# Attention before two MLPs: TensorE takes the attention steps in pairs, and small work changes engines

**Profiler page.** The page is one execution under the profiler, slowest core; times in us unless marked ns, Lnnn a source line. Parts: engine busy times, 40 slices in busy tenths (PEclk is TensorE's granted clock), DMA queues, the critical chain, the costliest instruction groups (busy, mean ns, idle before and its releaser), DMA issues.

```text
span 488.8 us, 8176 instructions
## 1 busy us (share of the span) xinstructions
PE 480.9 (98%) x3128; PEld 409.8 (84%) x3128; DVE 260.1 (53%) x690; ACT 144.0 (29%) x367; POOL 182.9 (37%) x256
## 2 busy tenths in 40 slices
PE   8999999999999999999999999999999999999997
PEld 7778787888998988989888888888888888888885
DVE  7989985687756767653344334333433343334330
ACT  4878773343233242431111111121111112111111
POOL 4689996999930041030999960000000000000000
PEclk9999999999999999999999999999999999999999
DMA  7998561310000005422000000020000002000002
GB/s 190 261 229 226 157 202 49 110 64 1 1 1 0 2 0 176 168 69 104 1 0 1 1 1 0 0 87 0 1 0 1 0 1 79 9 1 1 0 1 86
DMA packets 17209, 27.89 MB, mean 57 GB/s; under 512 B 1488, under 2 KB 8208, under 8 KB 17168
## 3 DMA queue, kind: packets, MB, share of 16 engines
q1 hardware_dynamic: 16352, 26.95, 17.9%
q10 hardware_dynamic: 816, 0.39, 0.3%
HBM read 24.20 MB, written 3.15 MB: 56 GB/s over the span
## 4 chain that ended last, share of the span: by engine, by line
PE 91%; POOL 4%; DVE 2%; ACT 1%; issue 1%; DVEq 0%; POOLq 0%; ACTq 0%
PE bank L680 27%; PE bank L697 27%; PE bank L576 14%; PE bank L603 14%; PE bank L534 3%; PE bank L517 3%; PE bank L588 2%; PE bank L500 2%; POOL pr L422 2%; ACT pr L729 1%; POOL xl L383 1%; POOL wil L383 1%; DVE den L1043 0%; DVE sb L1035 0%; DVE bias L1025 0%
## 5 line engine op out<-in xcount | busy, mean ns | idle before, releaser
L1194 DVE TENSOR_SCALAR gw<-bank,acol 128x512 f32<-128x512 f32 x48 | 36.0, 750 | 143.2 <-PE bank L680 142.8
L890 ACT ACTIVATE gh<-gw 128x512 fp32r<-128x512 f32 x48 | 30.2, 632 | 209.9 <-PE bank L697 206.9
L680 PE MATMUL bank<-xh,w1h 128*128 128x512 f32 x192 | 75.0, 391 | 0.0
L680 PE MATMUL bank<-xh,w1l 128*128 128x512 f32 x192 | 74.7, 389 | 0.0
L680 PE MATMUL bank<-xl,w1h 128*128 128x512 f32 x192 | 74.7, 389 | 0.0
L697 PE MATMUL bank<-w2h,gh 128*128 128x512 f32 x192 | 74.7, 389 | 0.0
L697 PE MATMUL bank<-w2l,gh 128*128 128x512 f32 x192 | 74.7, 389 | 0.0
L697 PE MATMUL bank<-w2h,gl 128*128 128x512 f32 x192 | 74.7, 389 | 0.0
L729 ACT ACTIVATE pr<-sb,nmx 128x168 f32<-128x168 f32 x96 | 40.6, 424 | 18.4 <-DVE nmx L1035 18.4
L422 POOL TENSOR_SCALAR pr<-pr,inv 128x168 f32<-128x168 f32 x96 | 38.2, 419 | 14.2 <-DVE inv L1046 14.2
L603 PE MATMUL bank<-lnh,woh 128*128 128x384 f32 x128 | 42.9, 335 | 0.0
(11 more groups left out here) (99 smaller groups left out, 786.4 us busy)
## 6 DMA issues: line engine op xcount, KB each, us to landing
w_raw<-in_moe_w_in SPq DMA_DIRECT2D x4, 1024.0 KB, 6.1
w_raw<-in_moe_w_out SPq DMA_DIRECT2D x4, 1024.0 KB, 10.2
vw<-in_v SPq DMA_DIRECT2D x8, 384.0 KB
out<-ostg SPq DMA_DIRECT2D x12, 256.0 KB, 3.5
qT<-in_q SPq DMA_DIRECT2D x7, 384.0 KB, 4.3
kT<-in_k SPq DMA_DIRECT2D x7, 384.0 KB, 5.2
wi_raw<-in_moe_w_in SPq DMA_DIRECT2D x4, 512.0 KB, 4.9
wo_raw<-in_moe_w_out SPq DMA_DIRECT2D x4, 512.0 KB, 4.4
```

Source lines behind the costliest of these rows:

```text
L680: last = nc.tensor.matmul(gps[n % 4], w[:, q, kk, P * c:P * (c + 1)], x, start=(kk == 0 and w is w1h and x is hi), stop=(kk == KD - 1 and ...
L890: nc.scalar.activation(gh[n % GRING][:, :], gw[:, n % 2, :], ACT.Copy).then_inc(gh_ready, 1)
L1194: nc.vector.tensor_scalar(dst, src, 0.0, acol[:, f:f + 1], ALU.min, ALU.mult).then_inc(gneg_done, 1)
```

**Old kernel.**

| what | us |
|---|---|
| time, median of 3 (lowest, highest) | 490.61 (490.23, 490.63) |
| the profiled execution's own time | 490.64 |
| span of the profiled execution | 488.8 |
| PE busy | 480.9 (98%) |
| DVE busy | 260.1 (53%) |
| ACT busy | 144.0 (29%) |
| POOL busy | 182.9 (37%) |

**Task.**

```python
scores = scale * q @ k.T + bias              # bias = -slope[h] * dist, slope[h] = 2 ** -(h + 1)
scores = where(is_global | is_local, scores, -1e9)
a = exp(scores - max(scores))
a = a / (sum(a) + 1e-09)
x = (a @ v)                                  # 1536 tokens x 512 after the heads are put together
h = x @ w_in                                 # 512 -> 1024
solu = h * softmax(h)
x = (layernorm(solu) * g_ln) @ w_out         # 1024 -> 512
h = x @ w1                                   # 512 -> 2048
out = (max(h, 0) + alpha * min(h, 0)) @ w2   # 2048 -> 512
```

**Modification.** TensorE's loop goes by pairs of steps: scores m, scores m+1, transposes m-2, values m-4, values m-3, transposes m-1. VectorE's loop follows that order, ScalarE's stays by single steps. pT gets three places in place of two, so an evacuation waits for values two steps back. The addition of 1e-9 goes from VectorE to ScalarE. The eight bias tables are made from one table (distance, with a huge number where masked): four on ScalarE, two on GpSimd, two on VectorE. GpSimd's first seven splits of w_in come after earlier steps, and the second split of x after step 21 in place of 20. The last scores, and more of the last values and transposes, stand ahead of the first MLP's first tile. The buffers eb0 and the PSUM banks of the first MLP change places.

```diff
-    WARM_STEP = (8, 16, 8)
+    WARM_STEP = (8, 16)
-        pT = at("pT", XH + 16384, [P, 2, 2, 2, 2, P])
+        pT = [at(f"pT{n}", off, [P, 2, 2, 2, P]) for n, off in enumerate((XH + 16384, XH + 20480, M2 + 28672))]
# GpSimd
-            pool.wait_ge(bias_made, 1)
+            pool.wait_ge(tab_ready, 1)
+            for h in (4, 5):
+                last = nc.gpsimd.tensor_scalar(bias[:, h, :], dist, -slope(h), 1.0, ALU.mult, ALU.mult)
+            last.then_inc(bias_pool, 1)
-            IN_AT = {5: 0, 7: 1, 9: 2, 11: 3, 13: 4, 14: 5, 16: 6, 17: 7}
-            X_AT = {19: 0, 20: 1}
+            IN_AT = {4: 0, 5: 1, 7: 2, 9: 3, 11: 4, 13: 5, 15: 6, 17: 7}
+            X_AT = {19: 0, 21: 1}
# TensorE
-            for m in range(STEPS):
+            for m in range(0, STEPS, 2):
                 scores(m)
+                scores(m + 1)
+                if m < 2 * len(WARM_STEP):
+                    keep_busy(WARM_STEP[m // 2])
+                if m >= LAG_T:
+                    transposes(m - LAG_T)
                 if m >= LAG_V:
                     values(m - LAG_V)
-                elif m > 0:
-                    keep_busy(WARM_STEP[m - 1])
+                    values(m + 1 - LAG_V)
                 if m >= LAG_T:
-                    transposes(m - LAG_T)
-                if m == STEPS - 2:
-
-                    pe.wait_ge(max_done, 4 * m)
-                    pe.wait_ge(wi_ready, 2 * KD)
-                    up(0, parts=range(0, 2))
-                if m == STEPS - 1:
-                    up(0, parts=range(2, 4))
+                    transposes(m + 1 - LAG_T)
+            pe.wait_ge(wi_ready, 2 * KD)
+
+            pe.wait_ge(max_done, 4 * (STEPS - 1))
+            up(0, parts=range(0, 2))
+            transposes(STEPS - 2)
             values(STEPS - 4)
-            transposes(STEPS - 2)
+            values(STEPS - 3)
+            up(0, parts=range(2, 4))
+            transposes(STEPS - 1)
             pe.wait_ge(max_done, 4 * STEPS)
             up(1, parts=range(0, 2))
-            values(STEPS - 3)
-            transposes(STEPS - 1)
-            up(1, parts=range(2, 4))
             values(STEPS - 2)
             values(STEPS - 1)
+            up(1, parts=range(2, 4))
# ScalarE
+            def sums(m):
+
+                act.wait_ge(exp_done, 2 * m + 2)
+                wait(act, inv_ready, m)
+                nc.scalar.activation(den[:, :], rsum[:, m % 2, :], ACT.Copy, bias=1e-9).then_inc(den_ready, 1)
+            act.wait_ge(tab_ready, 1)
+            for h in range(4):
+                last = nc.scalar.activation(bias[:, h, :], dist, ACT.Copy, scale=-slope(h))
+                if h % 2:
+                    last.then_inc(bias_act, 1)
                 exps(2 * m)
                 exps(2 * m + 1)
+                sums(m)
                 if m >= LAG_T:
                     evac_p0(m - LAG_T)
# VectorE
-            def bias_of(hp):
...
-                    last = nc.vector.scalar_tensor_tensor(bias[:, h, :], dist, -slope, mask, ALU.mult, ALU.add)
+            def last_bias():
+                for h in (H - 2, H - 1):
+                    last = nc.vector.tensor_scalar(bias[:, h, :], dist, -slope(h), None, ALU.mult)
             def inverses(m):
-                dve.wait_ge(exp_done, 2 * m + 2)
-                wait(dve, inv_ready, m)
-                nc.vector.tensor_scalar(den[:, :], rsum[:, m % 2, :], 1e-9, None, ALU.add).then_inc(den_ready, 1)
                 dve.wait_ge(den_ready, m + 1)
                 wait(dve, pn_ready, m - 1)
                 nc.vector.reciprocal(inv[:, m % 2, :], den[:, :]).then_inc(inv_ready, 1)
             def evac_p1(m):
-                wait(dve, pv_done, m - 1)
+                wait(dve, pv_done, m - 2)
-            for m in range(STEPS):
+            for m in range(0, STEPS, 2):
                 maxes(2 * m)
                 maxes(2 * m + 1)
-                if m + 1 < H // 2:
-                    bias_of(m + 1)
+                if m == 2:
+                    last_bias()
+                if m >= LAG_T:
+                    evac_p1(m - LAG_T)
+                maxes(2 * m + 2)
+                maxes(2 * m + 3)
+                inverses(m)
                 if m >= LAG_V:
                     evac_x(m - LAG_V)
+                    evac_x(m + 1 - LAG_V)
                 if m >= LAG_T:
-                    evac_p1(m - LAG_T)
-                inverses(m)
+                    evac_p1(m + 1 - LAG_T)
+                inverses(m + 1)
```

More of the change, by code:

```diff
@@ L51, in attention_then_two_mlps @@
     DEEP = 4
-    SUMS = 5
+    SUMS = 4
     RING = 4
@@ L184, in attention_then_two_mlps @@
         lnl = at("lnl", M2 + 16384, [P, K1, WT], f32r)
-        eb = [at("eb0", M2 + 28672, [P, F1]), at("eb1", WK + 12288, [P, F1])]
+        eb = [at("eb0", WK + 16384, [P, F1]), at("eb1", WK + 12288, [P, F1])]
         solu_at = at("solu", M2 + 49152, [P, 4, F1])
@@ L202, in sps @@
         def sps(m, e, j):
-            bank = banks[3 if m % 2 and m < STEPS - 1 else 0]
+            bank = banks[3 if m % 2 else 0]
             return bank[:, j, WIN * e:WIN * (e + 1)]
-        hps = [banks[n][:, :, :].rearrange("p a n -> p (a n)") for n in (3, 0)]
+        hps = [banks[n][:, :, :].rearrange("p a n -> p (a n)") for n in (0, 3)]
         trps = [banks[1][:, n, :] for n in range(2)]
@@ L211, in attention_then_two_mlps @@
         g_ops = banks[2][:, 0, 0:P]
-        gps = [banks[n][:, w, :] for n in (3, 0) for w in range(2)]
+        gps = [banks[n][:, w, :] for n in (0, 3) for w in range(2)]
         ops2 = [banks[1 + n // 2][:, n % 2, :] for n in range(CTILES)]
@@ L230, in attention_then_two_mlps @@
         zeros_ready, pt_zeros_ready = sem("zeros_ready"), sem("pt_zeros_ready")
-        tab_step, bias_made, sums_set = sem("tab_step"), sem("bias_made"), sem("sums_set")
+        tab_step = sem("tab_step")
+        tab_ready, bias_act, bias_pool, bias_dve = sem("tab_ready"), sem("bias_act"), sem("bias_pool"), sem("bias_dve")
         glob_ready = sem("glob_ready")
@@ L257, in regions, with slope @@
             return kT[:, u % DEEP, REG:].rearrange("p (r c) -> p r c", c=REG)
+        def slope(h):
+            return 2.0 ** (-8.0 * (h + 1) / H) / SCALE
+        dist = tab[:, 2, :]
         def window(n, j):
@@ L491, in scores @@
                     pe.wait_ge(pt_zeros_ready, 1)
-                wait(pe, max_done, 4 * (m if m == STEPS - 1 else m - 1))
+                wait(pe, max_done, 4 * (m - 1))
                 for e in range(2):
@@ L535, in values @@
                                                     vw[0:ROWS, par, i, j, D * h:D * (h + 1)],
-                                                    pT[0:ROWS, m % 2, e, j, h, :], start=(h == 0), stop=(h == 1))
+                                                    pT[m % 3][0:ROWS, e, j, h, :], start=(h == 0), stop=(h == 1))
                 last.then_inc(pv_done, 1)
@@ L732, in exps @@
                 last.then_inc(exp_done, 1)
+            def sums(m):
+                act.wait_ge(exp_done, 2 * m + 2)
+                wait(act, inv_ready, m)
+                nc.scalar.activation(den[:, :], rsum[:, m % 2, :], ACT.Copy, bias=1e-9).then_inc(den_ready, 1)
             def evac_p0(m):
-                wait(act, pv_done, m - 1)
+                wait(act, pv_done, m - 2)
                 act.wait_ge(t_done, m + 1)
-                nc.scalar.activation(pT[0:FIRST_ROWS, m % 2, :, :, :, 0:HALF], ptps[0][0:FIRST_ROWS, :, :, :, :],
+                nc.scalar.activation(pT[m % 3][0:FIRST_ROWS, :, :, :, 0:HALF], ptps[0][0:FIRST_ROWS, :, :, :, :],
                                      ACT.Copy)\
@@ L795, in _ @@
                    .then_inc(first_in[m], 16)
-            nc.scalar.activation(pT[:, :, :, :, :, 0:HALF].rearrange("p a e j h n -> p (a e j h) n"),
-                                 ident[:, 0:1].to_broadcast([P, 16, HALF]), ACT.Copy, scale=0.0)\
-                .then_inc(pt_zeros_ready, 1)
+            for t in pT:
+                last = nc.scalar.activation(t[:, :, :, :, 0:HALF].rearrange("p e j h n -> p (e j h) n"),
+                                            ident[:, 0:1].to_broadcast([P, 8, HALF]), ACT.Copy, scale=0.0)
+            last.then_inc(pt_zeros_ready, 1)
             glob_keys(0)
@@ L833, in _ @@
             for m in range(STEPS):
-                if m % PER_PAIR == PER_PAIR - 1 and m + 1 < STEPS:
-                    glob_keys((m + 1) // PER_PAIR)
+                if m % PER_PAIR == 1 and m + PER_PAIR - 1 < STEPS:
+                    glob_keys(m // PER_PAIR + 1)
                 exps(2 * m)
                 exps(2 * m + 1)
+                sums(m)
                 if m >= LAG_T:
                     evac_p0(m - LAG_T)
+            evac_p0(STEPS - 2)
             evac_x(STEPS - 4)
+            evac_x(STEPS - 3)
             b_exp(0)
-            evac_p0(STEPS - 2)
-            evac_x(STEPS - 3)
             evac_p0(STEPS - 1)
@@ L1007, in tables @@
             def tables():
-                near, dist, mask = (tab[:, n, :] for n in range(3))
```

(34 more changed lines are left out.)

**After the run.** New time over old: 1.0025, so close to no change.

The changed kernel takes 491.78 us (median of 13 executions, 490.96 to 493.38) against 490.62 us before (490.23 to 490.66): a ratio of 1.0025, 95% interval 1.0017 to 1.0034. It is slower by a quarter of a per cent, where 486.4 us had been predicted. The profiled execution took 492.49 us, its span is 490.7 us, so its trace shows 0.7 us more than the median has.

What follows compares the result with a forecast made beforehand. TensorE was taken to set the pace first, GpSimd from 49.10 us to the split at 71.38, then TensorE to the end. Gains of 1.4 and 2.76 us, about 4.2, gave 486.4 us, 484.3 to 490.0 us 8 times in 10.

Steps and rivals of the forecast that it cites:

- At the end the gain is surer: End of the attention: blocks of scores, values and transposes move ahead of TensorE's wait for GpSimd, saving 2.76 us.
- should reach the end unchanged: From the end of the attention on, TensorE is the unbroken chain, so earlier gains or losses reach the end in full.
- time in which TensorE idles: Before the wait for the last split of x: idle TensorE time said to take in three blocks, 2.76 us.
- The strongest way to end slower: Attention: in-order VectorE and ScalarE wait for both halves of a pair, 0.25 us per step, 493.9 us; slower, chance 0.12.
- The pace of pairs: First long attention stretch: one scores-to-values change less in two steps, 0.24 us each, about 1.4 us over twelve or so steps.
- GpSimd as the pace of the second stretch: Attention, 49.10 to 71.50 us: GpSimd busy 21.26 of 22.40 us, the chain running through it to the split at 71.38.
- Earlier weight splits: Attention: they fill 3 us of GpSimd's 6.43 us idle, against 1.53 us more normalisation; last split about 1.4 us earlier, near 70.0.
- The sum: Whole kernel: 1.4 us in the attention plus 2.76 us at its end, about 4.2 us less, 486.4 us.
- VectorE and ScalarE: First long stretch: losing the addition frees VectorE (29.55 of 32.80 us busy); ScalarE takes it up from 27.29 us, little to spare.
- The bias tables: Start of the kernel: they move it by well under a microsecond either way.

**Why the prediction was wrong.**

**The main cause.** The change was worth about 3.5 us in the attention and lost some 4.6 us again at its end, because it put TensorE's last pieces into a new order and left VectorE's order as it was. VectorE copied the transposes of the last two steps out only behind the first MLP tile's maximum and behind its normalisation; the new order made TensorE want both copies earlier, and put more of the MLP behind them. With only those two copies moved ahead on VectorE the kernel took 487.18 us, against 491.78 us as changed and 490.63 us before. Of these 4.60 us the trace of the changed kernel shows 4.1: 2.0 us of waiting for the first copy, 1.1 us lost to half the clock behind that wait, 1.0 us of waiting for the second. The rest is not traced; traces with the same attention came to the first MLP tile up to 1.4 us apart. Theory B, that the softmax of the first tiles sets the time whatever TensorE does, expected no gain of this; theory C, that pairs cost time in themselves, expected more than 490.6 us. Both fell. Of B this much is left: with the copies moved ahead that softmax does set the pace behind the attention, and takes some 0.4 us of the gain.

**The step that failed** is "At the end the gain is surer": one block of scores, one of values and one of transposes, 2.76 us, moved ahead of TensorE's wait for GpSimd, were to come off the time in full. The three blocks did move ahead and were done before the first MLP tile. But the sum stopped at the start of the first MLP tile and took for granted that what is gained before it "should reach the end unchanged". It was not read off the diff which of VectorE's copies each moved piece waits for. The row needed was in the trace of the kernel before:

```profile
88.66 0.68 DVE L1051 COPY pT<-bank 116x512 f32<-116x512 f32 x1
```

There the copy of step 23 ran at 88.66 us, behind the normalisation, and did no harm only since half an up-projection (2.95 us, from 87.24 to 90.19) stood in TensorE's queue between the transposes and the values that need the copy. The change took that half tile away from in front of the values. Putting the last values first in the kernel before, alone, took it to 492.28 us, 1.65 us slower.

The same step also put the three blocks into "time in which TensorE idles". There was not so much: in the 22.40 us up to that wait TensorE had been busy 21.63 us, and its wait for the split was 0.35 us. What made room for the blocks was in good part the faster pairs, as counted below.

**The strongest way to end slower** was named wrongly too: VectorE and ScalarE, working strictly in order, were to make every step 0.25 us longer. The steps grew shorter, 5.23 us for two against 5.52. The in-order wait that cost the time came twice, behind the loop.

**The pace of pairs** was under-counted. Predicted: one change from scores to values less in two steps, and with it one gap of 0.24 us. By the new order there are two changes less, four where there were six. Measured: 5.23 us per pair against 5.52 us for two steps, 0.29 us, of which 0.16 us comes from two score blocks run together (1.30 against 2 x 0.73) and 0.14 us from two blocks of values (1.90 against 2 x 1.02). The Trainium skill, "TensorEngine Tiling (Array Packing)", section "Key Properties", says that a change of tiling mode drains TensorE. The trace fits this, though no run here shows a drain by itself: scores, transposes and values load weights of 64x64, 64x84 or 64x116, and 116x64, and the time saved is at changes from one to another.

**GpSimd as the pace of the second stretch** (from 49.10 to 71.50 us) held for the kernel before, though it kept TensorE waiting for little, and ended with the change. Earlier weight splits were predicted to bring the last split from 71.4 to about 70.0 us; it ended at 70.95, but TensorE never waited for it, as it was itself busy with the attention until 71.75. The gain that was expected there did not show in the trace of the changed kernel: at step 6 it was 0.92 us ahead of the kernel before (its scores at 22.17 against 23.09 us), and then three pauses of 0.47 to 0.76 us between 25 and 35 us left it 1 us behind at step 10 (35.13 against 34.16 us). From there each pair took back 0.29 us. In the trace of the kernel with both copies moved, only one pause of 0.23 us stands in those 10 us; what makes the longer ones is open.

**The sum** of 4.2 us was near to what the attention gave, partly by luck. In the kernel with both copies moved the first MLP tile started at 70.55 us, 0.97 us earlier than before, with the 2.76 us of moved work done: 3.7 us, of which 3.45 us reached the measured time. From step 10 on its seven pairs took 36.61 us for work that had taken 40.12 us; seven times 0.29 us are 2.0 of the difference, and the other 1.5 us are waits of TensorE that are gone. It had reached step 10 0.2 us earlier. The prediction had 1.4 us for the pairs, too little and in the earlier stretch, and 2.76 us for idle time, too much; the two errors made up for each other.

**VectorE and ScalarE** had the room that was counted on: in the stretch from 16.3 to 49.1 us VectorE went from 29.55 to 24.82 us and ScalarE from 27.29 to 28.85 us of 32.80. The bias tables moved the first exponentials by 0.2 us (8.64 against 8.81 us).

**What to carry to other kernels.**

When pieces of work change places in one engine's queue, list for each what it waits for, and look where that stands in the other engine's queue: a copy that was late and harmless becomes a wait as soon as its reader moves ahead or loses the work that stood between. Cheap releases (a copy of 0.7 us that empties a bank) belong ahead of long or waiting work in an in-order queue, above all where one stage hands over to the next. A gain is not booked at the end of the stage where it arises; follow it to the first point at which both kernels have done the same work.

**What the runs showed of the hardware that was not expected.**

- A wait of TensorE can cost more than its length. After 4.06 us of idling (the kernel with the copy of step 22 moved alone) the granted clock read 0.62 and then 0.50, the 1.2 GHz level, until about 95 us, and the twelve matmuls of half a tile took 4.86 us where they take 2.97 us at full clock. The Trainium skill, "TensorE: Matmul & The Clock Gate", section "What's actually happening", says that the clock is gated by how busy TensorE has been lately; the traces agree in that each fall in them stands behind idle time of TensorE.
- The same wait did not always do this. 2.01 us of idling was followed by a fall to 0.51 in the profiled execution of the changed kernel and by none in that of the kernel with the half tile put back; 1.23 us in the kernel before with the last values first was followed by none. In the kernel with both copies moved, the clock read 0.50 from 18 to 20 us, some 2 us behind a wait of 1.23 us that ended at 15.72 us; in the changed kernel's profile the clock stayed at 1.00 behind the same wait.
- The times spread as well, 490.96 to 493.38 us in 13 executions of the changed kernel, 490.23 to 490.66 in those of the kernel before, and the clock alone does not explain it. The three executions of the changed kernel with a mean granted clock of 1.000 took 491.07, 491.09 and 491.63 us, and the two fastest, both 490.96 us, had 0.997 and 0.996. In the kernel with the half tile put back the two such executions were the fastest of ten, 488.38 and 488.47 us, where the others took 489.32 to 491.54. The start of the first MLP tile also varied, from 70.31 to 71.75 us, in four traces with the same attention; why is open.
- VectorE's queue let nothing pass: with 8.02 us of idle time and its operand ready since 75.7 us, the copy waited for the maximum ahead of it. The Trainium skill, "TensorE: Matmul & The Clock Gate", section "Architectural detail: the array is 16× 32×32, not 1× 128×128", says that VectorE and ScalarE are strictly first in, first out, and the trace of VectorE agrees.
